# Spreading a weights' product in units of three matmuls, moving ScalarE's negative parts forward, and running down products in pairs

**Trace summary.** The page is one execution under the profiler, slowest core; times in us unless marked ns, Lnnn a source line. Parts: engine busy times, 40 slices in busy tenths (PEclk is TensorE's granted clock), DMA queues, the critical chain, the costliest instruction groups (busy, mean ns, idle before and its releaser), DMA issues.

```text
span 1020.1 us, 18286 instructions
## 1 busy us (share of the span) xinstructions
PE 959.8 (94%) x6656; PEld 871.2 (85%) x6656; DVE 665.7 (65%) x1648; ACT 417.2 (41%) x976; POOL 514.7 (50%) x604
## 2 busy tenths in 40 slices
PE   3699967999999999999999999999999999999998
PEld 2566635787878787879999999999999999999998
DVE  6899998998999998932333242333765656657544
ACT  5666666666666666533323222222411212103111
POOL 4977878756666766432443333242732524426322
PEclk9799997999999999999999999999999999999999
DMA  7289898776868676657154222222150200200001
GB/s 270 74 256 283 264 323 234 218 211 205 239 188 250 176 217 200 194 158 292 71 191 160 93 94 93 92 94 75 49 207 1 94 1 1 94 1 21 28 1 47
DMA packets 57017, 146.95 MB, mean 144 GB/s; under 512 B 8544, under 2 KB 24928, under 8 KB 54880
## 3 DMA queue, kind: packets, MB, share of 16 engines
q1 hardware_dynamic: 45936, 113.35, 34.5%
q10 hardware_dynamic: 10992, 32.45, 10.9%
HBM read 74.33 MB, written 27.79 MB: 100 GB/s over the span
## 4 chain that ended last, share of the span: by engine, by line
PE 69%; DVE 13%; POOL 5%; issue 4%; DMA 4%; ACT 3%; SPq 1%; ACTq 1%; POOLq 0%
PE psum L843 18%; PE psum L802 11%; PE psum L788 10%; PE psum L855 10%; PE psum L747 9%; PE psum L709 6%; DVE nmx L1107 4%; PE psum L692 3%; DVE e_ring L1120 3%; PE psum L760 2%; DMA zbuf<-ybuf 2%; POOL g L1326 2%; DVE g_raw L1152 1%; DMA k_raw<-k 1%; POOL w_a L1326 1%
## 5 line engine op out<-in xcount | busy, mean ns | idle before, releaser
L1326 POOL TENSOR_TENSOR g<-g_raw,g 128x288 fp32r<-128x288 f32 x160 | 132.7, 840 | 227.5 <-ACT g L982 211.2
L692 PE MATMUL psum<-ks,qs 128*128 128x288 f32 x640 | 119.3, 315 | 39.6 <-DVE e_ring L1120 27.0
L692 PEld LDWEIGHTS psum<-ks,qs 128*128 128x128 f32 x640 | 99.4, 201 | 54.8 <-DVE e_ring L1120 36.7
L1355 POOL TENSOR_SCALAR e_ring<-e_ring,rden,uni 128x576 f32<-128x576 f32 x144 | 119.1, 828 | 53.6 <-DVE rden L1131 47.5
L944 ACT ACTIVATE e_ring<-psum,nmx 128x576 f32<-128x576 f32 x144 | 106.9, 742 | 81.8 <-DVE nmx L1107 81.8
L1152 DVE SCALAR_TENSOR_TENSOR g_raw<-g_raw,beta_sb,psum 128x288 f32<-128x288 f32 x128 | 65.3, 513 | 105.3 <-ACT g_raw L978 105.2
L978 ACT ACTIVATE g_raw<-psum 128x288 f32<-128x288 f32 x128 | 52.6, 411 | 167.8 <-PE psum L788 159.5
L1107 DVE TENSOR_REDUCE nmx<-psum 128x1 f32<-128x576 f32 x144 | 108.4, 753 | 17.9 <-PE psum L692 17.5
L1120 DVE SCALAR_TENSOR_TENSOR e_ring<-psum,thr,e_ring 128x576 f32<-128x576 f32 x144 | 115.3, 800 | 4.9 <-ACT e_ring L944 4.2
L1139 DVE STREAM_TRANSPOSE ybuf<-e_ring 128x576 f32<-128x576 f32 x144 | 110.6, 768 | 0.8 <-POOL e_ring L1355 0.8
L802 PE MATMUL psum<-g,w_b 128*128 128x288 f32 x768 | 106.0, 296 | 4.5 <-POOL g L1326 4.1
(11 more groups left out here) (86 smaller groups left out, 1410.0 us busy)
## 6 DMA issues: line engine op xcount, KB each, us to landing
zbuf<-ybuf SPq DMA_DIRECT2D x96, 180.0 KB, 3.8
zbuf<-ybuf SPq DMA_DIRECT2D x96, 144.0 KB, 3.9
xy<-xs SPq DMA_DIRECT2D x12, 1152.0 KB, 5.2
raw_a<-weights SPq DMA_DIRECT2D x49, 256.0 KB, 6.5
q_raw<-q ACTq DMA_DIRECT2D x16, 576.0 KB, 6.0
xs<-x_hl SPq DMA_DIRECT2D x32, 288.0 KB, 6.5
k_raw<-k ACTq DMA_DIRECT2D x15, 576.0 KB, 7.3
zbuf<-ybuf ACTq DMA_DIRECT2D x32, 180.0 KB, 4.9
```

What stands on the lines that cost most here:

```text
L692: last = mm(dst, qs[:, par, at:at + P], ks[:, par, part, h, cols], start=(m == 0), stop=(m == 2 * len(terms) - 1))
L1326: sub = lambda out_, a, hi: nc.gpsimd.tensor_tensor(out_, a, hi.bitcast(F32), ALU.subtract)
L1355: nc.gpsimd.tensor_scalar(e, e, rden[:, i:i + 1], uni[:, i:i + 1], ALU.mult, ALU.add)\
```

**Old kernel.**

| what | value |
|---|---|
| time, median of 3 runs | 1025.37 us (1024.33 to 1026.24) |
| the profiled execution | 1022.2 us |
| its span in the profile | 1020.1 us |
| TensorE (PE) busy | 959.8 us, 94% |
| VectorE (DVE) busy | 665.7 us, 65% |
| GpSimd (POOL) busy | 514.7 us, 50% |
| ScalarE (ACT) busy | 417.2 us, 41% |

**Task.**

```python
# q, k, v: (4, 8, 576, 64)
scores = scale * np.matmul(q, k.transpose(0, 1, 3, 2))
thresh = np.max(scores, axis=-1, keepdims=True) - tau
scores = np.where(scores >= thresh, scores, -1000000000.0)
attn = np.exp(scores - np.max(scores, axis=-1, keepdims=True))
attn = attn / (np.sum(attn, axis=-1, keepdims=True) + 1e-09)
x = np.matmul(attn, v)                     # then to (2304, 512)

h = x @ w_in                               # 512 x 2048
g = np.maximum(h, 0.0) + alpha * np.minimum(h, 0.0)
x = g @ w_out                              # 2048 x 512

a = x @ w1                                 # 512 x 1024
b = x @ w2
out = (a * b @ w3) @ w_out2                # w3 1024 x 1024, w_out2 1024 x 512
```

**Modification.** Three things change. The product of the weights is dealt out in units of three matmuls instead of six: in a step beside a product of values stands one unit (three matmuls), in the other steps two or three units (six or nine matmuls), and the product lasts from step 18 to step 54 where it lasted to step 49; the splitting of the weight pieces that follow is moved along. ScalarE's negative parts of hidden blocks that are finished late in a step (`hidden_late`) come first in the next step, where they came behind the copies of x, of weight pieces, of the product and of y. The down products of both feed-forward loops go through their outputs in pairs: the first seven hidden blocks of both outputs, then the eighth of both; before, one output after the other.

```diff
-PIECE_STEPS += [45, 46, 48, 49, 51, 52, 54, 55, 57, 58, 60, 61, 63, 64, 66, 67]
-PRODUCT_STEPS = [18 + 4 * i + a for i in range(FT) for a in range(4)]
+PIECE_STEPS += [45, 46, 48, 49, 54, 55, 59, 60, 61, 62, 64, 65, 67, 68, 70, 71]
+
+PRODUCT_SHARE = [2, 2, 2, 3, 2, 3, 2] + [1] * 5 + [3, 2, 3, 2] + [1] * 5 + [3, 2, 3, 2] + [1] * 5 + [3, 2, 3, 2] + [1] * 3
+PRODUCT_STEPS = [18 + at for at, n in enumerate(PRODUCT_SHARE) for part in range(n)]
...
 def product_at(s):
-    if s not in PRODUCT_STEPS:
-        return None
-    return divmod(PRODUCT_STEPS.index(s), 4)
+
+    return [divmod(n, FT) for n, at in enumerate(PRODUCT_STEPS) if at == s]
...
-            def product(i, a):
-
-                if a == 0:
+            def product(i, jt):
+
+                if jt == 0:
                     split_pieces(FT + 2 * (i + 1))
                     if i >= 2:
                         pe.wait_ge(s_wpl, i - 1)
-                for jt in (2 * a, 2 * a + 1):
-                    slot = early_slot(FT + 2 * i + jt // 4)
-                    for wp, xp in ((0, 0), (0, 1), (1, 0)):
...
+                slot = early_slot(FT + 2 * i + jt // 4)
+                for wp, xp in ((0, 0), (0, 1), (1, 0)):
...
-                for m in range(KD):
-                    n = 0
-                    for f in range(FT):
-                        if m == 0:
-                            pe.wait_ge(sem_lo, base + (f + 1))
-                        for wp, gp in ((0, 0), (0, 1), (1, 0)):
-                            last = mm(psum[:, 4 + m, 0:CH], wt(wp, f, m), g[:, gp, f, :],
-                                      start=(n == 0), stop=(n == 3 * FT - 1))
-                            n += 1
-                    last.then_inc(done, 1)
+                for pair in range(0, KD, 2):
+                    for fs in (range(FT - 1), [FT - 1]):
+                        for m in (pair, pair + 1):
+                            for f in fs:
+                                if m == 0 or f == FT - 1 and m == 1:
+                                    pe.wait_ge(sem_lo, base + (f + 1))
+                                for wp, gp in ((0, 0), (0, 1), (1, 0)):
+                                    last = mm(psum[:, 4 + m, 0:CH], wt(wp, f, m), g[:, gp, f, :],
+                                              start=(f + wp + gp == 0), stop=(f == FT - 1 and wp == 1))
+                            if FT - 1 in fs:
+                                last.then_inc(done, 1)
...
                 for ck, m in y_done(s - 2):
                     store_y(ck, m)
+                for ck, f in hidden_late(s - 1):
+                    if (ck, f) == (0, 0):
+                        for m in range(2):
+                            act.wait_ge(s_wc_out[m], 16 * FT // 2)
+                    negative_of(ck, f, fbank(f))
                 for part in range(X_PARTS):
                     if pair_at(s, LAG_X[part // 2]) is not None:
                         x_hi(pair_at(s, LAG_X[part // 2]), part)
...
                 for ck, m in y_done(s - 1):
                     y_out(ck, m)
-                for ck, f in hidden_late(s - 1):
-                    if (ck, f) == (0, 0):
-                        for m in range(2):
-                            act.wait_ge(s_wc_out[m], 16 * FT // 2)
-                    negative_of(ck, f, fbank(f))
```

More of the change, by code:

```diff
@@ L198, in product_at, with product_end @@
 def product_at(s):
-    if s not in PRODUCT_STEPS:
-        return None
-    return divmod(PRODUCT_STEPS.index(s), 4)
+    return [divmod(n, FT) for n, at in enumerate(PRODUCT_STEPS) if at == s]
+def product_end(i):
+    return PRODUCT_STEPS[FT * i + FT - 1]
 def product_made(s):
-    at = product_at(s)
-    return at[0] if at and at[1] == 3 else None
+    made = [i for i in range(FT) if product_end(i) == s]
+    return made[0] if made else None
 def tile_at(s, lag=0):
@@ L265, in load_step @@
 def load_step(k):
-    return 0 if k < 2 * FT else PRODUCT_STEPS[4 * product_before(k) + 3] + 2 + max(0, k - N_WP - FT) // 2
+    return 0 if k < 2 * FT else product_end(product_before(k)) + 2 + max(0, k - N_WP - FT) // 2
 def build(nc, q, k, v, tau, alpha, weights, out):
@@ L756, in product @@
                         pe.wait_ge(s_wpl, i - 1)
-                for jt in (2 * a, 2 * a + 1):
-                    slot = early_slot(FT + 2 * i + jt // 4)
-                    for wp, xp in ((0, 0), (0, 1), (1, 0)):
[L760 to L763, removed]
+                slot = early_slot(FT + 2 * i + jt // 4)
+                for wp, xp in ((0, 0), (0, 1), (1, 0)):
+                    last = mm(product_bank(i), w_a[:, wp, slot, (jt % 4) * P:(jt % 4 + 1) * P], w_a[:, xp, jt, :],
+                              start=(jt == 0 and wp + xp == 0), stop=(jt == FT - 1 and wp == 1))
+                if jt == FT - 1:
                     last.then_inc(s_wp, 1)
@@ L774, in _ @@
                     unit(ck, kind, x, i)
-                if product_at(s):
-                    product(*product_at(s))
+                for i, jt in product_at(s):
+                    product(i, jt)
             def hidden(cc, w, at, par, loads):
```

**After the run.** The edit saved 0.88% of the run time.

The changed kernel takes 1015.6 us (median of 7 runs, 1012.64 to 1018.83) against 1024.33 us for the kernel before on the same chips (7 runs, 1021.93 to 1026.24). The ratio is 0.9912, with a 95% interval of 0.9890 to 0.9934: 9.0 us faster. The prediction was 1017.5 us with a range of 1013 to 1022.5, so the sum held; the terms behind it held less well, as the experiments show. The profiled execution took 1012.78 us, its span is 1010.7 us.

A forecast was written before the change was run, and what follows sets the result against it. TensorE, 94% busy, was taken to bound the kernel, with VectorE its rival in attention. Gains of 4, 4 and 1.5 us sum to 9.5, less 1.5 for DMA queues: 1017.5 us, range 1013 to 1022.5.

The forecast's parts named there:

- the product of the weights: Beside attention: 10.5 us less from heavy steps, 6.3 us more from light steps, leaving a gain of 4 us.
- the down products: Feed-forward: pairs want the eighth block after 42 matmuls instead of 21, removing nearly all TensorE's 4.1 us wait: 4 us.
- the negative parts: Hidden products beside attention: negative parts first gain only where copies stood ahead of them: 1.5 us.
- the DMA queues: Queues full behind the product, at a share of 1.04, could hold back moved probabilities: 1.5 us taken off.
- The heavy steps: 15 steps beside products of values, three matmuls fewer each: perhaps 0.7 us less per step, 10.5 us in all.
- The second term: Eight light steps, without a product of values, get nine matmuls and grow some 0.8 us each: 6.3 us more.
- the prediction's rival: VectorE already sets the pace on average, so heavy steps shrink by little; slower had chance 0.05.
- room for steps 52 to 54: Product units moved to these steps fall where TensorE has room, 14.23 us busy of 22.
- the wait of 4.1 us: Down products: TensorE's wait for the last low parts of g, nearly all to go with pairs.
- The way to a slower time that the prediction named: Light steps and steps 52 to 54 grow by full matmuls, product costs 6 us, about 1028 us; slower 0.05.

**Why the prediction was right.**

The kernel became 9 us faster, and the forecast of 8 us was close. It was the sum of 4 us for the product of the weights, 4 us for the down products and 1.5 us for the negative parts, less 1.5 us for the DMA queues. One of the three gains was three times too small, one nearly twice too large, and one somewhat too large. That the errors cancelled is luck.

The main cause is the order in ScalarE's list beside attention. With the negative parts first and nothing else, the kernel took 1019.81 us against 1024.58 (ratio 0.9956), 4.5 of the 9 us (interval 3.1 to 6.0). The prediction gave this 1.5 us, because it priced it by TensorE's wait of 7.2 us for activations and took little of that. The step that failed was to look at one waiter. VectorE was the other: it waited 12.6 us for negative parts beside attention, 7.6 with this change alone and 7.7 with all three, and what stands behind the activation in its list is the minimum of the next tile's scores, which releases the exponential and so the whole step. One such step fell from 3.56 to 3.20 us, and steps like it come twice in each chunk of 18 steps.

The product of the weights was forecast at 4 us: 10.5 us from steps beside products of values, less 6.3 us for eight steps with nine matmuls. The heavy steps gave what was said: eight of them (steps 26 to 29 and 35 to 38) took 26.5 us before and 21.4 after, 0.64 us each against a forecast of 0.7. The second term was wrong: eight light steps (30 to 33 and 39 to 42) took 21.6 us before and 21.4 after, though four of them got nine matmuls. VectorE was busy 21.5 of these 21.6 us and set their length. TensorE had been idle 1.1 us in them and was idle 0.05 us after; nine matmuls take 2.25 us against 1.55 for six, 2.8 us more in four steps, and where the part of it beyond the idle time went is not worked out. Adding the full length of matmuls to a step that another engine sets was the mistake. Over all 16 steps the time fell from 48.1 to 42.7 us, of which VectorE is busy 42.6. So the prediction's rival, that VectorE sets the pace, was right for the light steps and wrong only for the heavy ones. The forecast also read room for steps 52 to 54 off the window from 150 to 172 us (TensorE 14.23 us busy of 22), but in the kernel before those steps lie at 137 to 146 us, where TensorE was busier (window, length, busy us of PE, PEld, DVE, ACT and POOL, then granted clock, DMA share, GB/s):

```profile
137.00:144.00 7.00, 5.99 (x36) 3.15 (x35) 6.15 (x19) 2.63 (x7) 4.30 (x7) 1.00 1.04 323
```

That misreading cost nothing: steps 52 to 55 took 11.6 us before and 11.5 after.

By step 44 the changed kernel was 6.3 us ahead. What the forecast lacked was the loss behind it: 1.8 us gone by step 66 in the changed kernel, and nearly all gone with the product alone, which measured 0.7 us. With the product later, the weight loads that wait for its slots start later, and the copies of those pieces stayed at their steps in ScalarE's list; with the product alone ScalarE stood 4.77 us before one of them, the exponential behind it. With these copies three steps later at most, the product alone gained 3.9 us (ratio 0.9962), while the later copies by themselves gained nothing (0.9995). Its one trace lost most of this again to TensorE's waits for moved probabilities, so that the late loads are the whole of the loss is not shown. I had taken 1.5 us off for the DMA queues in general; the loss was of that size in the whole change, and part of it is indeed TensorE's wait for moved probabilities, 5.3 us between 100 and 520 us where it was 1.7. In the whole change the product is worth 2.3 to 3.5 us.

The down products were forecast at 4 us and gave 2.2 (ratio 0.9979). The mechanism, later use of the last hidden block, is right for the eighth block. The mis-sized term was the wait of 4.1 us taken as one for the eighth: its four pieces of 0.97 us come after 18 matmuls, before and after the change, so they are for the seventh block, and they stayed (3.9 us). Only 0.24 us of the row was for the eighth. The rest of the gain was in no row of TensorE's waits: in four chunks the 78 matmuls behind the longer wait took 10.64 us instead of 11.01, 1.5 us in all. VectorE makes four sums of weights ahead of that activation. With the sums moved behind the eighth activation the wait fell to 0.8 us and the kernel gained 3.0 us on the changed one; with the pairs split after the sixth block instead, it went entirely and the kernel took 1008.95 us, ratio 0.9844.

The way to a slower time that the prediction named did not come about: the light steps did not grow. A product with nine matmuls in every light step from the start did cost 22.5 us, by another cause: TensorE waited 16.6 us for the weight pieces' low parts.

**What to carry to other kernels.**

Price a move in one engine's list by every engine that waits for the moved work and by what stands next in their lists, not by the longest waiter's row alone; and where another engine sets a step, look at what that engine has left to do before you add the matmuls' full length to it. Before you hide a wait by reordering, count the matmuls done when it strikes, since that names the operand that is late, and compare how long the matmuls behind it take, since a short delay can be hidden there. When work is moved later, move what waits for its buffers too: a copy whose load is now late holds everything behind it in its list.

**What the runs showed of the hardware.**

After a wait of TensorE the granted clock was lower and the same matmuls took longer. In the changed kernel four score matmuls take 0.69 us at full clock (91.86 us, granted clock 1.00); after the 3.87 us wait for moved probabilities four take 1.33 us:

```profile
164.43 1.34 PE L714 MATMUL psum<-zbuf,vs 128*64 128x256 f32 x4 [3.87 <-DMA zbuf<-ybuf]
...
165.70 1.33 PE L697 MATMUL psum<-ks,qs 128*128 128x288 f32 x4
```

Windows of the same kernel (columns as above, the clock third from the end) show the clock between its two levels of 1.2 and 2.4 GHz there:

```profile
158.00:164.00 6.00, 2.57 (x16) 1.25 (x15) 4.81 (x14) 3.52 (x9) 5.92 (x8) 1.00 1.04 272
164.00:168.00 4.00, 3.57 (x14) 2.08 (x16) 0.94 (x4) 0.14 (x1) 2.17 (x3) 0.57 0.98 377
168.00:172.00 4.00, 4.00 (x29) 2.76 (x25) 3.78 (x13) 2.98 (x6) 2.82 (x3) 1.00 0.11 43
```

The four score matmuls took 0.64 us more than at full clock, and the four matmuls of values ahead of them 1.34 us where four of the same shape took 0.76 behind a shorter wait (in the product alone, at 111.76): 1.2 us on top of the wait for these eight. How much of that reached the kernel's time is not shown. The step from 63 to 64 took 6.7 us against 3.3 in the kernel before, 3.4 us more, and the kernel before had a wait of 1.3 us there itself.

The other thing I had not expected is how closely the same code repeats outside the stretch with much DMA. The four waits of the down products are 0.97 us each, and the tail behind attention was 585.1 to 585.5 us in all four profiled kernels with the pairs split after the seventh block and the sums in their place. It is not always so: with the old order it was 587.6 us in the kernel before and 588.7 to 588.9 in four others. These four show two waits for g in the first down product behind attention, 1.2 to 1.4 us together, which the kernel before does not have.
